# Transposing attention probabilities by VectorE blocks and SBUF-to-SBUF transfers, not by TensorE

## The edit

From tile 4 on, VectorE transposes P in blocks of 32 x 32 within SBUF, and twelve SBUF-to-SBUF transfers a tile put the blocks in their places in `pair_pT`; each transfer moves 32 (or 8) partitions x 8 heads x 32 elements of 4 bytes. The TensorE transposes and the two PSUM copies of these tiles go. `attend_pair` is one slot later. A score matmul covers one head: 64 rows and 72 columns, without the zero padding, so there are twice as many. SyncE issues its loads in the order in which their buffers are last read, not in that of their use. The SBUF layout is laid out by hand to make room. Cut to its core:

```diff
-            at(b0 + 4, "transpose_p", t)
+            at(b0 + 2, "spread_p", t)
             if t % 2:
-                at(b0 + 5, "attend_pair", t - 1)
+                at(b0 + 6, "attend_pair", t - 1)
...
+            starts[stage, args] = now if now < prelude else max(last_read[i], prelude)
+            last_read[i] = now
...
+        SPREADS = 16 * 4 * 3
+        sync_order = sorted(order, key=lambda item: starts[item])
...
+            def spread_p(t):                                  # SyncE
+                e.wait_ge(s_blocks, t + 1 - TPB)
+                if t % 2 == 0:
+                    e.wait_ge(s_pv, t)
...
+                for b in range(3):
+                    rows = min(SP - b * BLK, BLK)
+                    for a in range(P // BLK):
+                        col = t % 2 * P + a * BLK
+                        e.dma_start(pair_pT[b * BLK:b * BLK + rows, :, col:col + BLK],
+                                    blocks[a * BLK:a * BLK + rows, :, b * BLK:(b + 1) * BLK]).then_inc(p_spread, 16)
...
-            for stage, args in order:                         # SyncE
+            for stage, args in sync_order:
...
             def scores(t):
...
                 for m in range(PAIRS):
-                    at = (m % 2) * 2 * SP
                     for b, row, _, n in tile_halves(t):
-                        i = e.matmul(banks[row:row + n, m // 2, at:at + 2 * SP], qT[:, 0, m * P + row:m * P + row + n],
-                                     kT[:, b % 2, m, :, :], start=True, stop=True)
+                        for par in range(2):
+                            rows = slice(par * D, (par + 1) * D)
+                            i = e.matmul(banks[row:row + n, par, m * SP:(m + 1) * SP], qT[rows, 0, m * P + row:m * P + row + n],
+                                         kT[rows, b % 2, m, :], start=True, stop=True)
...
             def attend_pair(t):
-                e.wait_ge(s_pT[0], t + 2)
-                e.wait_ge(s_pT[1], t + 2)
+                e.wait_ge(p_spread, spread_until(t + 1))
...
+            def spread_p(t):                                  # VectorE
+                e.wait_ge(s_prob, t + 1)
+                if t == TPB:
+                    e.wait_ge(s_pv, TPB)
+                    e.wait_ge(s_clear, 1)
+                else:
+                    e.wait_ge(p_spread, spread_until(t - 1))
+                e.transpose(prob_blocks, prob_wide[:, :, :].rearrange("p h s -> p (h s)")).then_inc(s_blocks, 1)
```

More of the change, by code:

```diff
@@ L43, in sem @@
             return ctx.enter_context(nc.semaphore(name))
[L46 to L53, removed]
@@ L54, in build, with put @@
-        kT = sb("kT", [P, 2, PAIRS, 2, SP])
+        SMALL, WO, WI, X, G, A, Y, RI, HOLD, END = 0, 704, 66240, 131776, 164544, 172736, 176832, 185024, 197312, 212800
+        arena = sb("arena", [P, END // 4])
+        origin = nc.sbuf_base - END
+        def put(name, at, shape, dt=f32):
+            return nc.alloc_sbuf_tensor_at(name, shape, dt, offset=origin + at)
+        wo_hi, wo_lo = (put(n, WO + i * 32768, [P, FC, DM], f32r) for i, n in enumerate(("wo_hi", "wo_lo")))
+        wi_hi, wi_lo = (put(n, WI + i * 32768, [P, FC, KC, P], f32r) for i, n in enumerate(("wi_hi", "wi_lo")))
@@ new lines, in build @@
+        x_hi, x_lo = (put(n, X + i * 16384, [P, 2, KC, NT], f32r) for i, n in enumerate(("x_hi", "x_lo")))
+        g_hi, g_lo = (put(n, G + i * 4096, [P, 2, NT], f32r) for i, n in enumerate(("g_hi", "g_lo")))
+        act_buf = put("act_buf", A, [P, 2, NT])
+        y_buf = put("y_buf", Y, [P, 4, NT])
+        ring = put("ring", RI, [P, RING, NT])
+        v_pool = put("v_pool", HOLD, [SP, 2, H * D])
+        kT = put("kT", HOLD + 4096, [P, 2, PAIRS, SP])
+        q_and_p = put("q_and_p", HOLD + 6400, [P, 2 * NT + 2 * P])
@@ L55, in build @@
+        prob_wide = put("prob_wide", HOLD + 11520, [P, H, 3 * BLK])
+        prob2 = put("prob2", G, [P, H, SP])
+        row_max, row_sum = (put(n, SMALL + i * 64, [P, 2, H]) for i, n in enumerate(("row_max", "row_sum")))
+        ident = put("ident", SMALL + 128, [P, P])
+        half = put("half", SMALL + 640, [P, 2])
         y_flat = y_buf[:, :, :].rearrange("p m n -> p (m n)")
-        pT = [sb("pT", [P, 2, NT])[:, :, :], y_buf[:, 0:2, :], act_buf[:, :, :]]
+        pT = [q_and_p[:, 0:2 * NT].rearrange("p (i n) -> p i n", i=2), y_buf[:, 0:2, :], act_buf[:, :, :]]
@@ L61, in build @@
         pair_pT = y_flat.rearrange("p (h n) -> p h n", h=H)
-        prob = [sb("prob", [P, H, SP])[:, :, :],
+        prob = [prob_wide[:, :, 0:SP],
                 y_flat[:, 2 * NT:2 * NT + H * SP].rearrange("p (h s) -> p h s", h=H),
[L65 to L70, removed]
+                prob2[:, :, :]]
@@ L73, in build @@
+        prob_blocks = q_and_p[:, NT:NT + H * 3 * BLK]
+        k_pool = prob_wide[:, :, :].rearrange("p h s -> p (h s)")[0:SP, 0:H * D]
         h_ps = [ctx.enter_context(nc.psum_tensor(f"h_ps{i}", [P, NT], f32))[:, :] for i in range(2)]
@@ L99, in build @@
         s_pv = sem("s_pv")
+        s_clear = sem("s_clear")
+        s_blocks = sem("s_blocks")
+        p_spread = sem("p_spread")
         s_prob = sem("s_prob")
-        s_kT_zero = sem("s_kT_zero")
         s_x_hi, s_x_lo = sem("s_x_hi"), sem("s_x_lo")
@@ L246, in build @@
             then("pool_v", 1, h)
-        then("clear_kT")
         then("warm", 10)
         then("narrow_ring")
+        prelude = len(order)
         for slot in range(2 * (STEPS + LAG)):
@@ L272, in build, with settle @@
         turn, size = 0, RING
-        def put(stage, args, consumed, transfers=1, spare=None):
+        starts, last_read = {}, [0] * (RING + KC)
+        def settle(stage, args, consumed, transfers=1, spare=None):
             nonlocal turn
@@ L281, in put @@
             tenant[i] = consumed
-        for stage, args in order:
+        for now, (stage, args) in enumerate(order):
+            starts[stage, args] = now
             if stage == "pool_k":
                 b, h = args
-                put(stage, args, (s_kp, b * H + h + 1), spare=h if b < 2 and h < KC else None)
+                settle(stage, args, (s_kp, b * H + h + 1), spare=h if b < 2 and h < KC else None)
             elif stage == "pool_v":
@@ L292, in build @@
                 v_ready[b] = dict(v_count)
-                put(stage, args, (s_vp[by], v_count[by]), spare=h - KC if b == 1 and h >= KC else None)
+                settle(stage, args, (s_vp[by], v_count[by]), spare=h - KC if b == 1 and h >= KC else None)
             elif stage == "transpose_q":
-                put(stage, args, (s_qT_ps, args[0] + 1), transfers=len(tile_halves(args[0])))
+                settle(stage, args, (s_qT_ps, args[0] + 1), transfers=len(tile_halves(args[0])))
             elif stage == "split_w_in":
-                put(stage, args, (s_wi_lo, args[0] * FC + args[1] + 1))
+                settle(stage, args, (s_wi_lo, args[0] * FC + args[1] + 1))
             elif stage == "split_w_out":
-                put(stage, args, (s_wo_lo, args[0] * FC + args[1] + 1))
+                settle(stage, args, (s_wo_lo, args[0] * FC + args[1] + 1))
             elif stage == "split_x2":
-                put(stage, args, (s_x_lo, TILES + (args[0] - NB) * KC + args[1] + 1))
+                settle(stage, args, (s_x_lo, TILES + (args[0] - NB) * KC + args[1] + 1))
             elif stage == "narrow_ring":
@@ L307, in build, with spread_until @@
                 q_landed[args[0]] = landed[Q_BUF]
+        SPREADS = 16 * 4 * 3
+        sync_order = sorted(order, key=lambda item: starts[item])
+        def spread_until(t):
+            return SPREADS * (t + 1 - TPB)
         def buffer_of(i):
@@ L373, in split_x2 @@
                 e.dma_start(buf, x2_scratch[m * P:(m + 1) * P, (n - NB) * NT:(n - NB + 1) * NT]).then_inc(loaded[i], 16)
+            def spread_p(t):
[3 more added lines that the diff above has]
+                if t == TPB:
+                    e.wait_ge(s_vp["gpsimd"], v_ready[1]["gpsimd"])
+                if t % TPB == 0 and t // TPB >= 2:
+                    for m in range(4):
+                        e.wait_ge(stored[m], 16 * (t // TPB - 1))
+                blocks = prob_blocks.rearrange("p (h s) -> p h s", h=H)
+                for b in range(3):
[4 more added lines that the diff above has]
+                                    blocks[a * BLK:a * BLK + rows, :, b * BLK:(b + 1) * BLK]).then_inc(p_spread, 16)
             def narrow_ring():
@@ L387, in sync_program @@
             part = {"pool_k": pool_k, "pool_v": pool_v, "transpose_q": transpose_q, "load_q": load_q, "split_w_in": split_w_in,
-                    "split_w_out": split_w_out, "split_x2": split_x2, "narrow_ring": narrow_ring, "add_y": add_y}
-            for stage, args in order:
+                    "split_w_out": split_w_out, "split_x2": split_x2, "narrow_ring": narrow_ring, "add_y": add_y,
+                    "spread_p": spread_p}
+            for stage, args in sync_order:
                 if stage in part:
@@ L405, in transpose_k @@
```

(55 more changed lines are left out.)

## The program it belongs to

```python
B, H, S, D = 8, 8, 576, 64;  pool = 8;  Sp = 72
k_p = k.reshape(B, H, Sp, pool, D).mean(axis=3)
v_p = v.reshape(B, H, Sp, pool, D).mean(axis=3)
scores = matmul(q, k_p.T) / sqrt(D)
attn = exp(scores - scores.max(-1));  attn = attn / (attn.sum(-1) + 1e-09)
x = matmul(attn, v_p)                     # -> 4608 tokens x 512
h = x @ w_in;  g = h - tanh(h);  x2 = g @ w_out          # 512 -> 2048 -> 512
h = x2 @ w2_in; g = h if h >= 1, 0 if h <= -1, else (h + 1)**2 / 4
y = g @ w2_out
```

## The kernel as it stood

| what | value |
|---|---|
| measured time, median of 3 | 1732.11 us (1728.32 to 1732.16) |
| profiled execution's time, and its span | 1729.8 us, 1728.0 us |
| TensorE (PE) busy | 1701.4 us, 98% |
| VectorE (DVE) busy | 795.6 us, 46% |
| ScalarE (ACT) busy | 483.6 us, 28% |
| chain that ended last | PE 93%, DVE 4%, DMA 1% |
| mean granted TensorE clock | 0.997 |
| transfers on the queue q1 (hardware_dynamic) | 114656 packets, 12.9% of 16 engines' span |
| store of 256 KB to the scratch, issue to landing | 2.9 us |

### Profiler output for the unedited kernel

The page is one execution under the profiler, slowest core; times in us unless marked ns, Lnnn a source line. Parts: engine busy times, 40 slices in busy tenths (PEclk is TensorE's granted clock), DMA queues, the critical chain, the costliest instruction groups (busy, mean ns, idle before and its releaser), DMA issues.

```text
span 1728.0 us, 20475 instructions
## 1 busy us (share of the span) xinstructions
PE 1701.4 (98%) x8088; PEld 1401.1 (81%) x8088; DVE 795.6 (46%) x1212; ACT 483.6 (28%) x843; POOL 188.6 (11%) x292
## 2 busy tenths in 40 slices
PE   7999999999999999999999999999999999999999
PEld 6787887888878878788888888888888888888887
DVE  8555445455364454634444343434343443434333
ACT  3342222222222222222244222222222222222222
POOL 5412102012030020300022000000000000000000
PEclk9999999999999999999999999999999999999999
DMA  5432122021121111211043000000000010100000
GB/s 163 115 84 73 27 56 48 7 62 43 33 66 37 33 42 37 68 31 43 23 118 116 25 29 21 25 25 19 30 19 31 16 34 13 37 6 25 1 25 25
DMA packets 120192, 74.76 MB, mean 43 GB/s; under 512 B 80928, under 2 KB 97312, under 8 KB 120096
## 3 DMA queue, kind: packets, MB, share of 16 engines
q1 hardware_dynamic: 114656, 55.62, 12.9%
q0 software_dynamic: 5440, 17.83, 2.7%
HBM read 54.53 MB, written 18.87 MB: 42 GB/s over the span
## 4 chain that ended last, share of the span: by engine, by line
PE 93%; DVE 4%; DMA 1%; ACT 0%; issue 0%; SPq 0%; POOL 0%; DVEq 0%
PE h_ps L490 15%; PE h_ps L491 15%; PE h_ps L495 15%; PE y_banks L514 8%; PE y_banks L516 8%; PE y_banks L515 8%; PE y_banks L510 7%; PE y_banks L511 7%; PE y_banks L512 7%; DVE prob L540 3%; PE a_banks L436 2%; PE a_banks L474 2%; PE a_banks L445 1%; DMA ring<-in_k 1%; DMA ring<-in_q 1%
## 5 line engine op out<-in xcount | busy, mean ns | idle before, releaser
L490 PE MATMUL h_ps<-x_hi,wi_hi 128*128 128x512 f32 x1152 | 453.3, 393 | 0.0
L491 PE MATMUL h_ps<-x_hi,wi_lo 128*128 128x512 f32 x1152 | 449.3, 390 | 0.0
L638 DVE SCALAR_TENSOR_TENSOR act_buf<-act_buf 128x512 f32<-128x512 f32 x144 | 99.6, 692 | 459.5 <-ACT act_buf L756 459.5
L495 PE MATMUL h_ps<-x_lo,wi_hi 128*128 128x512 f32 x1152 | 308.1, 389 | 0.0
L636 DVE TENSOR_TENSOR act_buf<-h_ps,act_buf 128x512 f32<-128x512 f32 x144 | 99.4, 690 | 361.3 <-ACT act_buf L754 361.3
L756 ACT ACTIVATE act_buf<-h_ps,half 128x512 f32<-128x512 f32 x144 | 99.4, 690 | 574.7 <-PE h_ps L495 574.7
L490 PEld LDWEIGHTS h_ps<-x_hi,wi_hi 128*128 128x128 f32 x1152 | 216.8, 188 | 45.2 <-issue 1.1
L495 PEld LDWEIGHTS h_ps<-x_lo,wi_hi 128*128 128x128 f32 x1152 | 216.3, 188 | 45.4
L491 PEld LDWEIGHTS h_ps<-x_hi,wi_lo 128*128 128x128 f32 x1152 | 216.8, 188 | 44.2
L510 PE MATMUL y_banks<-g_hi,wo_hi 128*128 128x512 f32 x576 | 229.9, 399 | 0.0
L511 PE MATMUL y_banks<-g_lo,wo_hi 128*128 128x512 f32 x576 | 225.0, 391 | 0.0
(11 more groups left out here) (96 smaller groups left out, 1253.6 us busy)
## 6 DMA issues: line engine op xcount, KB each, us to landing
x_scratch<-y_buf POOLq DMA_DIRECT2D x36, 256.0 KB, 2.9
ring<-x_scratch SPq DMA_DIRECT2D x36, 256.0 KB
ring<-in_v SPq DMA_DIRECT2D x60, 144.0 KB
ring<-in_moe_w_in SPq DMA_DIRECT2D x32, 256.0 KB
ring<-in_moe_w_out SPq DMA_DIRECT2D x32, 256.0 KB
out_y<-y_buf POOLq DMA_DIRECT2D x32, 256.0 KB, 2.6
ring<-in_k SPq DMA_DIRECT2D x56, 144.0 KB
ring<-in_q SPq DMA_DIRECT2D x496, 16.0 KB
```

The source lines that it names most:

```text
L490: e.matmul(bank, wi_hi[:, f, c, :], x_hi[:, n % 2, c, :], start=c == 0, stop=False)
L491: e.matmul(bank, wi_lo[:, f, c, :], x_hi[:, n % 2, c, :], start=False, stop=False)
L495: i = e.matmul(bank, wi_hi[:, f, c, :], x_lo[:, n % 2, c, :], start=False, stop=c == KC - 1)
L638: e.scalar_tensor_tensor(buf, buf, 1.0, buf, ALU.min, ALU.mult).then_inc(s_q2, 1)
```

## Expected

TensorE was taken to bound the kernel: 1732 us less 28 us of transposes plus about 9 us of waits for P and queries gives 1713 us, between 1699 and 1746 in 8 cases of 10.

## Measured

Change in run time: +7.9%.

The changed kernel takes 1865.0 us (median; 1863.8 to 1870.9) against 1730.2 us beside it: a ratio of 1.079, 95% interval 1.077 to 1.081. It is 135 us slower, where 19 us less was forecast (1713 us from 1732).

The account below looks back on a forecast made before the run.

Parts of the forecast that it names:

- about 9 us: Added to the sum for waits: 0 to 13 us for P over 16 pairs, 0 to 10 us for late queries.
- TensorE bounds the kernel, and 28 us of transposes leave it: TensorE, busy 98% of the span, 93% of the chain: dropping eight transposes of P a tile saves 32 x 0.87 = 28 us.
- The smaller score matmuls cost nothing, 5 us either way: Scores on TensorE: half the columns in twice as many matmuls, counted as nothing, with 5 us either way.
- VectorE's transpose takes 1.05 us: VectorE's transpose of P in an odd tile: 768 columns in about 1.05 us, ending near 427.0 us.
- An issue takes 0.43 us, the twelve 5.2: Issuing P's twelve transfers: 0.43 us each, 5.2 us together; the last lands some 2 to 3 us later.
- The pair's product waits 0 to 13 us for P: Product of each pair on TensorE: P arrives 0 to 0.8 us late in each of 16 pairs, 0 to 13 us.
- The queries behind the spread cost 0 to 10 us: Next tile's last eight query transfers, issued behind the twelve, land near when VectorE wants them: 0 to 10 us more.
- The prediction's other side: Issues nearer 0.8 us or crowding pieces: each spread about 4 us longer, TensorE waits, time near 1760 us; slower 0.25.
- pieces that crowd the DMA engines: The other side's alternative to dear issues: 128-byte pieces, 256 a transfer, crowd the DMA engines; near 1760 us, slower 0.25.

## Review

### Why the prediction was wrong

The main cause: the twelve SBUF-to-SBUF transfers that spread a tile's P (the spread) take 8.17 us to issue, one after the other, on the queue that also brings the next tile's queries and the next batch's keys. With three of the twelve issued (the rest of P not placed) the kernel took 1733.5 us, with all twelve 1865.0 us, and with all twelve at a third of their pieces 1880.2 us (the first and the last in one run each). So the number of issues costs the time, not what they carry.

The step that failed is the price of what waits behind these issues. The forecast put about 9 us for it, from an issue of 0.43 us and from queries and P alone; an issue took 0.61 us, TensorE stood idle 112 us longer, for queries, keys and P, and its lower clock cost about 52 us more.

Step by step, each with what the forecast said of it:

- **TensorE bounds the kernel, and 28 us of transposes leave it.** The transposes are gone from it, but they were the only term on the gaining side, and a small one. Before, TensorE stood idle for 11 us in the 782 us of the attention stretch; whatever made it wait could only add.
- **The smaller score matmuls cost nothing, 5 us either way.** Right: a full tile's scores take 1.05 us on the chain, 0.98 before, 2 us over 32 tiles. (The forecast took the row of 0.98 us for a tile split between two batches; the timeline shows 128 tokens to a matmul, so it is a full one.)
- **VectorE's transpose takes 1.05 us.** Right: 0.98.
- **An issue takes 0.43 us, the twelve 5.2.** This is the term that was mis-sized. The price was that of a query load (0.43 us, the same here); a transfer of the spread takes 0.61, one of 8 partitions 0.70, with 0.04 between them, 8.17 us in all.
- **The pair's product waits 0 to 13 us for P.** Measured 18.5 us, not far off, but partly by luck: TensorE was already held up elsewhere. With the queries put ahead of P's transfers in the queue this wait was 42 us.
- **The queries behind the spread cost 0 to 10 us.** Measured 46 us. In one tile (P's blocks transposed at 424.80 us) the last of them landed 13.4 us after VectorE's transpose of P; the forecast's own terms give 10.7 to 11.7, short by the mis-sized issues. What that lateness costs was misjudged too: VectorE takes its work in order, so while it waits for queries (5.47 us in that tile) it forms no feed-forward activations either, and the scores of the same tile stand in TensorE's path. Putting the queries ahead of the spread took this wait away and 55 us with it.
- **What the sum left out: the keys.** Eight loads of keys a batch stand in the same queue. The transposes of pooled keys of six batches waited 58 us, 11 us before. The prediction counted what is behind the spread for queries alone.
- **What the sum left out: the clock.** After a wait TensorE ran on at less than full clock: 0.61 in the 3.6 us behind one of 2.75 us, 0.91 over the whole attention stretch (1.00 before). Its busy time rose by 26 us although 28 us of transposes went and 2 us of scores came, so about 52 us (26 + 28 - 2), an estimate from these numbers, are lost clock.

The sum by what was measured is 112 us more idle and 26 us more busy in the attention stretch: 138 us, against 135 us in the time of the whole.

The prediction's other side (an issue of nearer 0.8 us, TensorE waiting in most tiles, 1760 us) had the right mechanism. Its price was too low, even with an issue dearer than the 0.61 us measured, because it knew neither keys nor clock. Its second half, pieces that crowd the DMA engines, is what the run with transfers of 8 partitions (1880.2 us) speaks against.

Reordering the loads was no cause: alone in the kernel before it changes nothing (1729.7 against 1730.9 us), and without it the changed kernel takes 1944.8 us.

Could another queue carry it? With the twelve transfers issued by GpSimd, at 0.58 us an issue, the kernel took 1810 us; the keys then waited for buffers that GpSimd freed late. What stays open is whether the transposes' 28 us can be had at all. Even with three transfers a tile the time was 4 us over that of before: 30 us of waits and a clock of 0.98 were left. No run had P's blocks placed without these issues.

The Trainium skill (DMA: Bandwidth & Descriptors, section "Issuing engines are not separate DMA queues") says that starting transfers from several engines saves only the sequencer's time to initiate them, "which is usually small relative to the DMA itself". The trace agrees for one issue at most: it took 0.61 us, and a transfer of queries landed 1.83 us after its issue. Twelve in a row took 8.17 us, and these were not small.

### What to carry to other kernels

Price a moved piece of work by the number of instructions that its new engine or queue must issue, and take that price from a transfer of the same kind, not from its neighbour. Then list everything that stands behind it on that in-order queue, and follow each to the engine that waits for it; one long burst of issues makes all of it late. On an engine with about 1% of idle time a wait can cost more than its length: here 112 us of waits came with about 52 us of lost clock.

### What the runs showed of the hardware

- The time to issue a transfer did not follow its size: on SyncE 0.61 us for the 32 KB of 32 partitions x 8 pieces of 128 bytes, 0.69 us for the 8 KB of 8 partitions x 8 pieces, 0.43 us for a query load of 16 KB in 128 pieces, and 0.32 us for a load of 256 KB from the scratch. On GpSimd the transfers of P took 0.58 us each.
- TensorE's granted clock was 1.00 up to an idle time of 2.75 us and 0.61 on average in the 3.6 us behind it, in which matmuls started 0.43 us apart; 4.8 us after its end they were 0.23 us apart again.
